# The v3·v_out product of the last layer made in pieces between the steps of the attention loop

**Profile.** How to read it: one execution, slowest core, us unless ns; L and a number is a source line. 1 busy time by engine, 2 the same in 40 slices (tenths; PEclk the granted TensorE clock), 3 DMA queues, 4 the chain that set the end, 5 groups by cost and what they waited for, 6 DMA issues and landing times.

```text
span 2377.9 us, 41575 instructions
## 1 busy us (share of the span) xinstructions
PE 2253.2 (95%) x16566; PEld 1908.3 (80%) x16566; DVE 685.4 (29%) x1292; ACT 515.6 (22%) x953; POOL 464.8 (20%) x393
## 2 busy tenths in 40 slices
PE   5888889789999999999999999999999999999996
PEld 4687788677888888888888888888888888788885
DVE  4455665352222222222222122222222222311111
ACT  3233233411121121121112112112111211322221
POOL 1111111111131131031113013113012210522321
PEclk7966666899999999999999999999999999999998
DMA  7544423300020020011002002001000100100000
GB/s 135 112 69 69 69 43 83 94 23 28 5 62 9 9 62 9 4 34 36 9 8 63 4 9 62 9 9 52 15 9 14 56 9 4 53 14 14 13 19 21
DMA packets 210568, 84.38 MB, mean 35 GB/s; under 512 B 155184, under 2 KB 203312, under 8 KB 210480
## 3 DMA queue, kind: packets, MB, share of 16 engines
q1 hardware_dynamic: 210480, 83.07, 15.2%
HBM read 71.94 MB, written 11.11 MB: 35 GB/s over the span
## 4 chain that ended last, share of the span: by engine, by line
PE 77%; DVE 1%; issue 1%; POOL 0%; ACT 0%; DMA 0%; DVEq 0%; ACTq 0%; POOLq 0%
PE mbank L1037 33%; PE mbank L1051 33%; PE mbank L1208 8%; PE mbank L1223 4%; DVE sums L975 0%; DVE x_lo L1170 0%; POOL early L895 0%; DMA stage<-v3o 0%; DVE early L959 0%; DVE h_lo L950 0%; DVE x_hi L1173 0%; ACT h_hi L924 0%; ACT x_lo L1133 0%; DVE stage L1186 0%; DVEq L674 0%
## 5 line engine op out<-in xcount | busy, mean ns | idle before, releaser
L950 DVE SCALAR_TENSOR_TENSOR h_lo<-mbank,h_hi 128x512 fp32r<-128x512 f32 x384 | 265.4, 691 | 962.2 <-ACT h_hi L924 962.1
L924 ACT ACTIVATE h_hi<-mbank 128x512 fp32r<-128x512 f32 x384 | 229.6, 598 | 1264.1 <-PE mbank L1037 1264.1
L1037 PE MATMUL mbank<-x_hi,w_hi 128*128 x1152 | 449.7, 390 | 13.5 <-DVE h_lo L950 12.1
L1037 PE MATMUL mbank<-x_lo,w_hi 128*128 x1152 | 449.2, 390 | 0.0
L1037 PE MATMUL mbank<-x_hi,w_lo 128*128 x1152 | 449.1, 390 | 0.0
L1051 PE MATMUL mbank<-h_hi,w_hi 128*128 128x512 f32 x1152 | 448.4, 389 | 0.0
L1051 PE MATMUL mbank<-h_hi,w_lo 128*128 128x512 f32 x1152 | 448.3, 389 | 0.0
L1051 PE MATMUL mbank<-h_lo,w_hi 128*128 128x512 f32 x1152 | 448.1, 389 | 0.0
L895 POOL TENSOR_TENSOR early<-early 128x512 f32 (+1 forms) x144 | 182.4, 1296 | 1119.0 <-DVE early L959 1092.9
L1037 PEld LDWEIGHTS mbank<-x_hi,w_hi 128*128 128x128 f32 x1152 | 216.8, 188 | 60.0 <-issue 14.9
L1037 PEld LDWEIGHTS mbank<-x_hi,w_lo 128*128 128x128 f32 x1152 | 217.0, 188 | 44.9
(11 more groups left out here) (135 smaller groups left out, 1941.2 us busy)
## 6 DMA issues: line engine op xcount, KB each, us to landing
stage<-in_moe_w_dram SPq DMA_DIRECT2D x128, 192.0 KB, 2.6
early<-p_rows SPq DMA_DIRECT2D x48, 256.0 KB, 3.2
early<-in_moe_w_dram SPq DMA_DIRECT2D x11, 512.0 KB, 4.5
k_pad<-in_k_dram SPq DMA_DIRECT2D x12, 384.0 KB, 6.6
k_rows<-in_k_dram SPq DMA_DIRECT2D x24, 192.0 KB, 5.0
q_pad<-in_q_dram SPq DMA_DIRECT2D x12, 384.0 KB, 6.4
v_raw<-in_v_dram SPq DMA_DIRECT2D x24, 192.0 KB, 4.3
x_rows<-y SPq DMA_DIRECT2D x96, 48.0 KB, 2.1
```

The costliest lines, as they stand in the source:

```text
L924: act.activation(h_hi[:, f % RING], banks[f % 2][:], ACT.Relu).then_inc(high_h, 1)
L950: dve.scalar_tensor_tensor(h_lo[:, f % RING], banks[f % 2][:], 0.0, h_hi[:, f % RING].bitcast(F32), ALU.max, ALU.subtract).then_inc(low_h, 1)
L1037: mm = pe.matmul(banks[f % 2][:], w[:, f, rows], x[:, k, tile], start=first, stop=(k == K - 1 and x is xl))
```

**Old kernel.**

| | before |
|---|---|
| median of three runs | 2380.88 us |
| profiled execution, its own time | 2379.68 us |
| span of its trace | 2377.9 us |
| PE busy | 2253.2 us (95%) |
| DVE, ACT, POOL busy | 685.4, 515.6, 464.8 us |
| mean granted TensorE clock | 0.942 |

**Computes.**

```python
def _attn_ref(q, k, v, beta):                 # B, H, S, D = 4, 8, 768, 48
    k_n = k / (np.linalg.norm(k, axis=-1, keepdims=True) + 1e-06)
    for t in range(S):
        y[:, :, t] = einsum(q_t, state)
        v_old = einsum(state, k_t)
        state = state + beta_t * outer(k_t, v_t - v_old)

def _moe_ref(x, w_gate, w1, w2): ...          # 3072 x 384, 8 experts, 1024 wide

def _moe2_ref(x, w1, w2, w3, w_out):          # w3: 1024 x 1024, w_out: 1024 x 384
    h = (x @ w1) * (x @ w2) @ w3
    return h @ w_out
```

**Patch.** The eight rows of the product are cut into 80 units, 16 of four transposes and 64 of one product, and these are made at 13 places in each body of the first five groups (11 in the fifth), one or two at each place: TensorE by `fill`, the copies by ScalarE in `take`. The transposes use bank 6 and the products bank 7, so the preparation of keys and queries has banks 4 and 5 alone, where it had four. ScalarE also issues the loads of the later rows of v3 and the stores of the result. The squares and norms of the second group's keys stand in steps 19 to 30 of the first inversion, no longer in steps 0 to 3 and 9 to 16. SyncE's queue before the loop has another order, and no waits on v3o.

```diff
-        prep_bank = banks[4:8]
+        prep_bank, v3_bank, v3o_bank = banks[4:6], banks[6], banks[7]
-MEASURE1 = 4
+LATE_NORMS = tuple(range(BLK - 1 - len(NORMS), BLK - 1))
+        FOLD_BODIES = 5
+        STEPS = [4 * GROUP + 1 + 2 * (g < GROUPS - 1) + 2 * (g < GROUPS - 2) for g in range(GROUPS)]
+        FOLD_STEPS = sum(STEPS[:FOLD_BODIES])
+        FOLDS = 2 * FC + FC * FC
+
+        def folds(g, step):
+            at = min(sum(STEPS[:g]) + step, FOLD_STEPS)
+            return range(FOLDS * at // FOLD_STEPS, FOLDS * min(at + 1, FOLD_STEPS) // FOLD_STEPS)
+
+        def fold(u):
+            if u < 2:
+                return "turn", 0, u
+            i, m = divmod(u - 2, FC + 2)
+            if i == FC - 1:
+                return "product", i, m
+            half, m = divmod(m, FC // 2 + 1)
+            return ("product", i, half * FC // 2 + m - 1) if m else ("turn", i + 1, half)
...
# SyncE, before the loop
             load_pad(k_tokens, 1, k_pad, kp_loaded)
             load_k(1)
+            load(v_in, 0, v_raw, v_loaded)
+            sp.wait_ge(made, at_q(0) + TURN)
+            load_pad(q_tokens, 1, q_pad, qp_loaded)
+            for i in range(2):
+                sp.dma_start(v3_sb[:, i], v3_in[i]).then_inc(v3_loaded[i], 16)
             sp.dma_start(v_out_sb, v_out.rearrange("(m p) n -> p m n", p=128)).then_inc(vo_loaded, 16)
-            load(v_in, 0, v_raw, v_loaded)
-            load_v3(1)
-            for i in range(2, FC + 2):
-                if i < FC:
-                    load_v3(i)
-                if i == 3:
-                    load_pad(q_tokens, 1, q_pad, qp_loaded)
-                if i == 4:
-                    load_k(2)
-                store_v3o(i - 2)
+            load_k(2)
             loop(body)
...
# ScalarE
+            def take_fold(u):
+                kind, i, m = fold(u)
+                if kind == "turn":
+                    act.wait_ge(v3_turn_done, 2 * i + m + 1)
+                    if i >= 2:
+                        act.wait_ge(v3o_done, i - 1)
+                    act.copy(v3_turned[:, i % 2, m * 512:m * 512 + 512], v3_bank[:]).then_inc(v3_turned_ready, 1)
+                    if m and i + 2 < FC:
+                        act.dma_start(v3_sb[:, i % 2], v3_in[i + 2]).then_inc(v3_loaded[i % 2], 16)
+                elif m == FC - 1:
+                    act.wait_ge(v3o_done, i + 1)
+                    ...
+                    act.copy(v3o_sb[:, i % 2], v3o_bank[:, 0:DM]).then_inc(v3o_ready, 1)
+                    act.wait_ge(v3o_ready, i + 1)
+                    act.dma_start(v3o_rows[i], v3o_sb[:, i % 2]).then_inc(v3o_stored[i % 2], 16)
...
# VectorE
             def between0(j):
-                if j in NORMS:
-                    norm_ops(1, 1, NORMS.index(j))
+                if j in LATE_NORMS:
+                    norm_ops(1, 1, LATE_NORMS.index(j))
...
# TensorE
             def bank(at, n):
-                if at + n >= 4:
-                    pe.wait_ge(copied, at + n - 3)
-                return prep_bank[n % 4]
+                if at + n >= 2:
+                    pe.wait_ge(copied, at + n - 1)
+                return prep_bank[n % 2]
+            def make_fold(u):
+                kind, i, m = fold(u)
+                if kind == "turn":
+                    ...
+                    for j in range(4):
+                        rows = slice((4 * m + j) * 128, (4 * m + j + 1) * 128)
+                        mm = pe.transpose(v3_bank[:, j * 128:(j + 1) * 128], v3_sb[:, i % 2, rows], ident[:])
+                    mm.then_inc(v3_turn_done, 1)
+                else:
+                    ...
+                    mm = pe.matmul(v3o_bank[:, 0:DM], v3_turned[:, i % 2, m * 128:(m + 1) * 128], v_out_sb[:, m],
+                                   start=(m == 0), stop=(m == FC - 1))
             def body(g, par, nxt, nxt2):
+                fill(g, 0)
                 compose(g, par)
                 for c in range(GROUP):
+                    fill(g, 4 * c + 1)
                     # residual quads
+                    fill(g, 4 * c + 2)
                     # write quads
+                    fill(g, 4 * c + 3)
                     # y quads
+                    fill(g, 4 * c + 4)
                     # update quads
                 # queries: fill 9 ahead of the transposes, fill 10 ahead of the products
                 # keys: fill 11 ahead of the transposes, fill 12 ahead of the grams
-            turn(0)
-            pe.wait_ge(vo_loaded, 16)
-            for i in range(FC):
-                v3o_row(i)
-            pe.wait_ge(v3o_ready, FC)
             loop(body)
```

More of the change, by code:

```diff
@@ L188, in body @@
                     sp.wait_ge(upd_done, TURNS * g)
+                    sp.wait_ge(v3o_done, FC)
+                    for i in range(2):
+                        sp.wait_ge(v3o_stored[i], 16 * FC // 2)
                     for i in range(K):
@@ L205, in body @@
                     load_pad(q_tokens, g + 2, q_pad, qp_loaded)
[L207 to L214, removed]
             load_pad(k_tokens, 0, k_pad, kp_loaded)
@@ L218, in _ @@
             load_pad(q_tokens, 0, q_pad, qp_loaded)
-            load_v3(0)
             sp.wait_ge(made, at_k(0) + TURN)
@@ L222, in _ @@
             load_k(1)
-            sp.dma_start(v_out_sb, v_out.rearrange("(m p) n -> p m n", p=128)).then_inc(vo_loaded, 16)
-            load(v_in, 0, v_raw, v_loaded)
-            load_v3(1)
-            for i in range(2, FC + 2):
-                if i < FC:
-                    load_v3(i)
-                if i == 3:
-                    load_pad(q_tokens, 1, q_pad, qp_loaded)
-                if i == 4:
-                    load_k(2)
-                store_v3o(i - 2)
+            load(v_in, 0, v_raw, v_loaded)
+            sp.wait_ge(made, at_q(0) + TURN)
+            load_pad(q_tokens, 1, q_pad, qp_loaded)
+            for i in range(2):
+                sp.dma_start(v3_sb[:, i], v3_in[i]).then_inc(v3_loaded[i], 16)
+            sp.dma_start(v_out_sb, v_out.rearrange("(m p) n -> p m n", p=128)).then_inc(vo_loaded, 16)
+            load_k(2)
             loop(body)
@@ L236, in _ @@
                 sp.wait_ge(y_stored[b], 32 * GROUPS * GROUP + 1)
-            for s in range(2):
-                sp.wait_ge(v3o_stored[s], 16 * FC // 2)
             sp.wait_ge(w_loaded, 16 * (K + 1))
@@ L288, in copy_wide @@
                 act.wait_ge(made, at + n + 1)
-                act.copy(dst[:, p:p + 8].rearrange("q p t -> q (p t)"), prep_bank[n % 4][:]).then_inc(copied, 1)
+                act.copy(dst[:, p:p + 8].rearrange("q p t -> q (p t)"), prep_bank[n % 2][:]).then_inc(copied, 1)
             def copy_turned(at, n, dst):
@@ L293, in copy_turned, with keys, queries, take @@
                 act.copy(dst.rearrange("q (c p) t -> q p c t", c=GROUP)[:, 4 * n:4 * n + 4],
-                         prep_bank[n % 4][:].rearrange("q (p c t) -> q p c t", p=4, c=GROUP)).then_inc(copied, 1)
-            def keys(g, par):
+                         prep_bank[n % 2][:].rearrange("q (p c t) -> q p c t", p=4, c=GROUP)).then_inc(copied, 1)
+            def keys(g, par, during=None):
+                if during is not None:
+                    take(during, (11,))
                 for j in range(TURN):
                     copy_turned(at_k(g), j, k_turned[par][:])
+                if during is not None:
+                    take(during, (12,))
                 for j in range(WIDE):
                     copy_wide(at_k(g), TURN + j, gram[par], 8 * j)
-            def queries(g):
+            def queries(g, during=None):
+                if during is not None:
+                    take(during, (9,))
                 for j in range(TURN):
                     copy_turned(at_q(g), j, q_turned[:])
+                if during is not None:
+                    take(during, (10,))
                 for j in range(WIDE):
                     copy_wide(at_q(g), TURN + j, gates, 8 * j)
+            def take_fold(u):
[9 more added lines that the diff above has]
+                    act.wait_ge(v3o_done, i + 1)
+                    if i >= 2:
+                        act.wait_ge(v3o_stored[i % 2], 16 * (i // 2))
+                    act.copy(v3o_sb[:, i % 2], v3o_bank[:, 0:DM]).then_inc(v3o_ready, 1)
+                    act.wait_ge(v3o_ready, i + 1)
+                    act.dma_start(v3o_rows[i], v3o_sb[:, i % 2]).then_inc(v3o_stored[i % 2], 16)
+            def take(g, steps):
+                for step in steps:
+                    for u in folds(g, step):
+                        take_fold(u)
             def lengths(g):
@@ L316, in body @@
                                    ).then_inc(t_copied, 1)
+                take(g, (0,))
                 for n in range(COMPOSE):
@@ L319, in body @@
                     slots = slice(16 * (n % 2), 16 * (n % 2) + 16)
-                    bank = prep_bank[n][:].rearrange("q (p t) -> q p t", p=16)
+                    bank = prep_bank[n % 2][:].rearrange("q (p t) -> q p t", p=16)
                     for h in range(2):
```

(50 more changed lines are left out.)

**Outcome.** The edit saved 1.4% of the run time.

The changed kernel takes 2346.03 us, the median of four runs (2342.97 to 2347.43), against 2380.42 us for the kernel before with a fourth run of it added (2374.51 to 2383.33). Its ratio to the kernel before is 0.9857, with a 95% interval of 0.9835 to 0.9879: about 34 us, or 1.4%, faster.

A forecast was written before the change was run, and what follows sets the result against it. TensorE was taken to bound the place where the change acts; front -45, fold in the loop +68, idle time filled -29 and fewer banks +3 gave -3 us, about 2378 us, between 2356 and 2402.

The forecast's parts named there:

- The front: Before the loop: folded-weight rows taken off TensorE and the 10.22 us key wait removed, first compose at about 63.6 us, 45 us gained.
- The units in the loop: Inside the attention loop on TensorE: the moved fold costs 68 us, against 50 us for eight rows at full clock.
- Waits filled: In the loop: fold work falling into TensorE's idle time is free, 29 us of about 30 us idle.
- Two banks: Preparation in the loop: two banks in place of four make TensorE wait more often for ScalarE's copies, 3 us.
- side path: In the loop: dense products raise the clock, fold and recurrence both cheaper, about 2360 us; faster by over 0.5% had 0.38.
- The way to a slower end: In the loop: clock stays low around the units, fold costs 100 us, about 2410 us; slower had chance 0.26.
- the rival's 2360 us: Time forecast if dense products raise the loop's clock, making fold and recurrence cheaper; faster by over 0.5% had 0.38.

**Why the prediction was wrong.**

The forecast was 2378 us, no change that matters, as the sum -45 + 68 - 29 + 3; measured were 2346.03 us against 2380.42, ratio 0.9857.

The main cause of the gain that was missed is TensorE's clock. In the attention loop the granted clock rose from 0.67 to 0.83, and the quads (the small matmuls of the recurrence: residual, write, y and update), whose number and shape did not change, took 46.9 us less (184.9 to 138.0 us, added up from the timelines). A stretch of the 64 y matmuls took 6.83 us at half clock before and takes 3.87 us at full clock now, in nine of the ten stretches that have units of v3·v_out beside them. That the units cause it was shown in three ways. With the units all ahead of the loop again, and the banks and queues as changed, the loop's clock was 0.67 and the kernel took 2386.39 us. With the same units at the same places, but products that contract 32 rows in place of 128 and take the same time at a given clock, the clock was 0.65 and the kernel took 2403.42 us. With the 16 units of each group in one bunch ahead of its quads, all ten stretches were slow again and it took 2376.15 us; its quads took 43.7 us more than with the units spread.

Point by point:

- The front: the loop would begin 45 us earlier. It begins 44.7 us earlier (63.77 in place of 108.48 us). Right. The reason given counted 10.22 us for the norms in late steps. With the norms in their early steps again and all else as changed, VectorE's wait for the keys is 7.67 us, since the load lands earlier, and the first compose starts at 71.31 us (2357.54 us in all). So 7.5 us are due to the norms. The other 2.5 us, up to the 73.8 us at which the first inverse was whole before, go with the keys that VectorE now gets 2.4 us earlier (37.42 in place of 39.84 us), which the forecast had not counted by itself.
- The units in the loop: 68 us, from a mean clock of 0.73. They took 70.2 us in the loop. The size was right. Its reason was not, so the closeness is in part luck: a single product at full clock takes 0.84 us here, from its start to the next, where one in a run of sixteen records ahead of the loop took 0.67 us, so the units were dearer alone and the clock higher than put.
- Waits filled: 29 us. The waits fell by 16.8 us (46.4 to 29.6). This term was too large by 12 us: 22.8 us of the waits before had no other engine behind them ("issue"), and of these only 5.6 us went.
- Two banks: 3 us. Compose and preparation (the matmuls that finish the inverses and make keys and queries ready) took 1.5 us more. With all units ahead of the loop the same steps took 5.0 us more than before. No run changes the number of banks alone, so neither figure is shown to be their price.
- The step that failed is what the sum left out: without a reason it held the durations of the quads fixed and took the loop's clock as given, from 0.50 to 0.76. With the quads' 47 us the terms are -44.7 + 70.2 - 16.8 + 1.5 - 46.9 = -36.7 us, which is the difference of the two spans (2377.9 and 2341.2 us). The prediction had this as a side path, "dense products raise the clock of the loop", and gave it 2360 us, 18 us less than its sum. It was the main path and worth 46.9 us.
- The way to a slower end, the clock low around the units and 2410 us, was near what products of 32 rows did (2403.42 us). So the two ends of the clock were 57 us apart, and nothing in the argument chose between them: the sum that gave 2378 us took neither, and the measured 2346.03 us lies below the rival's 2360 us too.

A hint stood in the trace of before: eleven of the twelve stretches of y matmuls ran at 0.50, while the eight rows of v3·v_out ahead of the loop, made of products of 128 rows, had a clock of 0.92 (busy for 38.0 of 43.0 us). It was no more than a hint, since the trace left open whether the gaps or the kind of matmul kept the clock low. A window with TensorE busy throughout, 6.83 of 6.83 us, had 0.50, but in the 19.57 us ahead of it, at 0.50 too, the engine was idle for 7.0 us. And near the end of the loop small matmuls alone, 17.42 us of them without a gap at 0.50, were followed by 8.38 us at 1.00. The products of 32 rows settled it for the added work: as busy a loop, and the lower clock. The page "TensorE: Matmul & The Clock Gate" of the Trainium skill, section "Part 1: The HAM clock gate", ties the clock to how busy the engine has lately been. By the busy share of the loops this case does not agree: 86% busy (before) went with 0.67, 91% (changed) with 0.83 and 94% (products of 32 rows) with 0.65.

What stays open: whether rows alone or rows times columns of the array count, since only 32 and 128 rows at 128 columns were run, which stretch stays slow when the units' phase shifts, and how long small matmuls alone must run without a gap before the clock rises, as it did near the end of the loop in the kernel before.

**What to carry to other kernels.**

Before pricing TensorE work that is moved, look at the granted clock of where it goes and ask what the work does to it. Small matmuls that fill little of the array can run at half clock though the engine is not idle, here for 17.42 us on end; full products scattered between them, closely, can pay for most of themselves by what the neighbours gain (70.2 us of units, 46.9 us gained in the quads). Keep such work in full-row products, and spread rather than bunched: here the whole kernel took 30 us more with the same units in bunches and 57 us more with a quarter of the rows.

**What the runs showed of the hardware.**

- TensorE at 100% busy in a stretch of small matmuls (48 or 64 rows, 64 columns) had a granted clock of 0.50; in nine of ten such stretches it had 1.00 where 384-column products of 128 rows stood beside them.
- Two loops that TensorE fills for over 90% had different clocks by the rows of the added products: 0.83 with 128 rows (91% busy), 0.65 with 32 rows (94% busy).
- Small matmuls alone do not exclude the higher clock: near the end of the kernel before, 17.42 us of them without a gap at 0.50 were followed by 8.38 us of them at 1.00.
- A stretch of packed small matmuls gains nearly as much from the clock as a large one: 6.83 us against 3.87 us for the same 64 matmuls, a factor of 1.76; a product of 128 rows and 384 columns, from its start to the next, took 1.58 us against 0.84 us, a factor of 1.88.
- Around a bunch of full products the clock rose 5.4 us after its start and fell 6.1 us after its end; 12 us after its end the quads ran at half clock.
